# Low parts of one weight in six pieces, and another order of the first angles and the first mix

### Which function is being tuned?

```python
# decayed linear attention, B=4, H=8, S=768, D=48; the state is complex, the output its real part
for t in range(S):
    S_re, S_im = ar * S_re - ai * S_im + k_t v_t, ar * S_im + ai * S_re   # |a| capped at 0.999
    y[:, :, t] = q_t @ S_re
x = y                                   # (B, 768, 384)
theta = x @ w_theta                     # 384 x 384
zr, zi = x * cos(theta), x * sin(theta)
y = w_tok_r @ zr + w_tok_i @ zi         # 768 x 768, over the tokens
u = x + y
x = u + relu(u @ w_ch)
gate = sigmoid(causal_conv(x, conv_w))  # 5 taps
out = (gate * (x @ w_val)) @ w_out
```

### What was edited?

The subtraction that makes the low parts of `wtr` is cut from two pieces into six, one for each token chunk, and moved from the end of phase 1 on VectorE into the first angles (`first_trig`). The first half of the angles uses banks 0, 1, 6 in place of 6, 7, 0, and waits for the token copies only ahead of its third chunk. ScalarE does the first two angles and the first rounding of z ahead of the last copy of x. The first mix has its own function: for chunks 0 to 3 all six outputs take their share of a chunk, then the first three outputs go through chunks 4 and 5, and then each of the last three does. Its last output uses bank 3 in place of 6. The other batches keep banks and order.

```diff
-        bTheta = [[banks[i] for i in js] for js in ((6, 7, 0, 3, 4, 5), (0, 6, 7, 6, 7, 1))]
-        bMix = [banks[i] for i in (0, 2, 6, 1, 7, 6)]
+        bTheta = [[banks[i] for i in js] for js in ((0, 1, 6, 3, 4, 5), (0, 6, 7, 6, 7, 1))]
+        bMix = [[banks[i] for i in js] for js in ((0, 2, 6, 1, 7, 3), (0, 2, 6, 1, 7, 6))]
...
             def theta(b, th):
-                if th == 0:
+                if th == 0 and not begins(b):
                     pe.wait_ge(xx_done, b * NC + NC)
...
                     if not later(b):
-                        if c == CH + 1:
+                        if c == CH - 1:
+                            pe.wait_ge(xx_done, NC)
+                        elif c == CH + 1:
                             pe.wait_ge(x_done, B * NC)
...
+            def first_mix(b):
+
+                pe.wait_ge(tfrac, CH)
                 for c in range(NC):
-                    if first and c % CP == 0:
-                        pe.wait_ge(wrl_done, c // CP + 1)
+                    pe.wait_ge(wrl_done, c + 1)
+                    if c % CP == 0:
                         pe.wait_ge(wil_done, c // CP + 1)
...
+                    z_of(b, c)
+                    for i in range(KT):
+                        mix_step(b, i, c)
+                    if c == 0:
+                        pe.wait_ge(tfrac, CH + 1)
+                    if c < NC - 2:
+                        for i in range(KT, U):
+                            mix_step(b, i, c)
+                for i in range(KT, U):
+                    for c in range(NC - 2, NC):
+                        mix_step(b, i, c)
...
                 high_wti(1)
                 high_wtr(1)
+                angle_tables()
+                trig(0, 0)
+                trig(0, 1)
+                high_z(0, 0)
                 copy_x(b, c + 2)
...
                 tokens_x(4)
                 tokens_x(5)
-                low_wtr(0)
-                low_wtr(1)
...
-            def low_wtr(j):
-                dve.wait_ge(wrh_done, j + 1)
-                rows = slice(j * CP, (j + 1) * CP)
-                nc.vector.tensor_tensor(wtrl[:, rows, :], wtr[:, rows, :], wtrh[:, rows, :].bitcast(F32),
+            def low_wtr(c):
+                dve.wait_ge(wrh_done, c // CP + 1)
+                nc.vector.tensor_tensor(wtrl[:, c, :], wtr[:, c, :], wtrh[:, c, :].bitcast(F32),
                                         ALU.subtract).then_inc(wrl_done, 1)
...
+            def first_trig():
+
+                turns(0, 0)
+                turns(0, 1)
+                low_wtr(0)
+                zs(0, 0)
+                turns(0, 2)
+                low_cos(0, 0)
+                zs(0, 1)
+                turns(0, 3)
+                low_cos(0, 1)
+                low_wtr(1)
+                zs(0, 2)
+                low_cos(0, 2)
+                turns(0, 4)
+                turns(0, 5)
+                low_wtr(2)
+                zs(0, 3)
+                low_cos(0, 3)
+                low_wtr(3)
+                zs(0, 4)
+                low_cos(0, 4)
+                low_wtr(4)
+                zs(0, 5)
+                low_cos(0, 5)
+                low_wtr(5)
```

More of the change, by code:

```diff
@@ L323, in theta_bank, with mix_bank @@
             return bTheta[0 if begins(b) else 1][c][:, 0:C]
+        def mix_bank(b, i):
+            return bMix[0 if begins(b) else 1][i][:, 0:TH]
         def angle_tiles(b, c):
@@ L641, in mix_step @@
                 th, m = divmod(i, KT)
-                o = bMix[i][:, 0:TH]
+                o = mix_bank(b, i)
                 rows = slice(c * C + m * P, c * C + (m + 1) * P)
@@ L648, in mix_step, with z_of, mix @@
                     last.then_inc(tok_ps, 1)
[L650 to L656, removed]
+            def z_of(b, c):
+                pe.wait_ge(zh_done, b * 2 * NC + 2 * (c + 1))
+                for zl in zl_done:
+                    pe.wait_ge(zl, b * NC + c + 1)
+            def first_mix(b):
+                pe.wait_ge(tfrac, CH)
                 for c in range(NC):
-                    if first and c % CP == 0:
-                        pe.wait_ge(wrl_done, c // CP + 1)
+                    pe.wait_ge(wrl_done, c + 1)
+                    if c % CP == 0:
                         pe.wait_ge(wil_done, c // CP + 1)
[L661 to L665, removed]
+                    z_of(b, c)
[9 more added lines that the diff above has]
+                        mix_step(b, i, c)
+            def mix(b, pending):
+                pe.wait_ge(o_done, b * U - U + KT)
+                pe.wait_ge(tfrac, b * NC + CH + 1)
+                for c in range(NC):
+                    z_of(b, c)
+                    for i in range(KT):
+                        mix_step(b, i, c)
                 for i in range(KT, U):
@@ L722, in batch @@
                 def batch(b, first, pending, more):
-                    mix(b, first, pending)
+                    if first:
+                        first_mix(b)
+                    else:
+                        mix(b, pending)
                     channels(b, first, more)
@@ L1158, in blocks @@
                             copy_xx(b0, c)
-                for th in range(2):
-                    trigs(b0, th)
+                if b0 == 0:
+                    trig(0, 2)
+                    high_z(0, 1)
+                    high_z(0, 2)
+                else:
+                    trigs(b0, 0)
+                trigs(b0, 1)
                 if b0 == 0:
@@ L1536, in u_sums @@
                     dve.wait_ge(tok_ps, b * U + i + 1)
-                    nc.vector.tensor_tensor(x2_half(i), bMix[i][:, 0:TH], half(xt, i), ALU.add).then_inc(u_done, 1)
+                    nc.vector.tensor_tensor(x2_half(i), mix_bank(b, i), half(xt, i), ALU.add).then_inc(u_done, 1)
             def x2_sums(b, th, ms=range(KT)):
@@ L1658, in blocks @@
             def blocks(b0):
-                trig(b0)
+                if b0 == 0:
+                    first_trig()
+                else:
+                    trig(b0)
                 if b0 == 0:
```

### What does the profiler show before the change?

One profiled execution on the slowest core, in us unless ns is written; L12 is line 12 of the kernel. 1 busy time (PEld: TensorE's weight loads), 2 busy tenths in 40 slices (PEclk: granted clock), 3 DMA queues, 4 the chain that ended last, 5 costly groups with the idle time before them and its releaser, 6 DMA issues.

```text
span 575.2 us, 10108 instructions
## 1 busy us (share of the span) xinstructions
PE 533.1 (93%) x3738; PEld 488.2 (85%) x3738; DVE 398.9 (69%) x598; ACT 347.9 (60%) x576; POOL 226.3 (39%) x196
## 2 busy tenths in 40 slices
PE   1798999999999999979999999999999999999986
PEld 0377777877788788869999989999899999899986
DVE  4889887889888868799416995029981079940592
ACT  7997868778877776737406773236770257732243
POOL 1172151514233342843817533235621375322352
PEclk9899989999999999999999999999999999999989
DMA  9708849090918364010002010120000120101002
GB/s 236 175 10 323 206 166 248 2 248 9 239 42 205 98 151 162 3 42 2 0 1 84 0 42 1 41 83 2 21 21 0 41 82 0 42 0 42 1 0 87
DMA packets 63225, 45.45 MB, mean 79 GB/s; under 512 B 51152, under 2 KB 58064, under 8 KB 62928
## 3 DMA queue, kind: packets, MB, share of 16 engines
q1 hardware_dynamic: 63184, 44.91, 27.4%
HBM read 35.40 MB, written 9.44 MB: 78 GB/s over the span
## 4 chain that ended last, share of the span: by engine, by line
PE 66%; DVE 17%; issue 7%; ACT 7%; POOL 1%; DMA 1%; SPq 0%; DVEq 0%; ACTq 0%; POOLq 0%
PE bank L602 12%; PE bank L603 12%; PE bank L604 12%; PE bank L371 6%; PE bank L383 6%; DVE gate L1556 5%; PE bank L411 4%; PE bank L393 4%; PE bank L416 3%; PE bank L434 2%; PE bank L448 2%; DVE wtrl L1484 2%; PE bank L451 2%; DVE gate L1588 2%; DVE gate L1506 1%
## 5 line engine op out<-in xcount | busy, mean ns | idle before, releaser
L1537 DVE TENSOR_TENSOR x<-bank,xt 128x384 f32<-128x384 f32 x24 | 13.4, 558 | 95.6 <-PE bank L604 95.6
L1740 POOL TENSOR_TENSOR kk<-kk,tb 128x384 f32<-128x384 f32 x21 | 25.6, 1219 | 111.7 <-ACT tb L810 111.4
L383 PE MATMUL bank<-qt,kt 96*128 96x128 f32 x384 | 52.4, 280 | 7.5 <-DVE kt L1289 4.2
L1556 DVE SCALAR_TENSOR_TENSOR gate<-x,cw,gate 128x384 f32<-128x384 f32 x72 | 56.4, 841 | 0.0
L383 PEld LDWEIGHTS bank<-qt,kt 96*128 96x128 f32 x384 | 46.7, 191 | 10.3 <-ACT qt L834 3.8
L1777 POOL TENSOR_TENSOR ul<-x,uh 128x384 fp32r<-128x384 f32 x24 | 23.9, 1017 | 78.5 <-ACT uh L1058 78.5
L602 PE MATMUL bank<-wtrh,zch 128*128 128x384 f32 x144 | 48.5, 337 | 1.1 <-DVE im L1500 0.7
L604 PE MATMUL bank<-wtrh,zcl 128*128 128x384 f32 x144 | 48.1, 334 | 0.0
L602 PE MATMUL bank<-wtih,zsh 128*128 128x384 f32 x144 | 48.1, 334 | 0.0
L603 PE MATMUL bank<-wtil,zsh 128*128 128x384 f32 x144 | 48.1, 334 | 0.0
L604 PE MATMUL bank<-wtih,zsl 128*128 128x384 f32 x144 | 48.1, 334 | 0.0
(11 more groups left out here) (185 smaller groups left out, 1644.1 us busy)
## 6 DMA issues: line engine op xcount, KB each, us to landing
kk<-k_dram SPq DMA_DIRECT2D x8, 576.0 KB, 5.6
qq<-q_dram SPq DMA_DIRECT2D x8, 576.0 KB, 7.7
vv<-v_dram SPq DMA_DIRECT2D x8, 576.0 KB, 6.4
x_dram<-gate SPq DMA_DIRECT2D x16, 288.0 KB, 4.3
xt<-x_dram SPq DMA_DIRECT2D x4, 1152.0 KB, 5.3
re<-a_re_dram SPq DMA_DIRECT2D x7, 576.0 KB, 3.9
im<-a_im_dram SPq DMA_DIRECT2D x7, 576.0 KB, 4.9
wtr<-w_tr_dram SPq DMA_DIRECT2D x1, 2304.0 KB, 9.6
```

Source lines behind the costliest of these rows:

```text
L383: last = nc.tensor.matmul(bA[j][:, n * P:(n + 1) * P], kt[0:D2, cols], qt[0:D2, c % 2, cols], start=True, stop=True)
L1556: nc.vector.scalar_tensor_tensor(half(gatec, i), x2c[:, m, th * TH + n:th * TH + n + TH], cw[:, m, n:n + 1], half(gatec, i), ALU.mult, ALU ...
```

### How fast was the old version?

| what | value |
|---|---|
| time, median of 3 runs | 576.06 us (576.0 to 578.21) |
| the profiled execution: its own time, its span | 577.05 us, 575.2 us |
| TensorE busy, granted clock over the span | 533.1 us (93%), 0.988 |
| VectorE, ScalarE, GpSimd busy | 398.9, 347.9, 226.3 us |
| chain that ended last, by engine | PE 66%, DVE 17%, issue 7%, ACT 7% |
| low parts of the first weight (L1484) on that chain | 2% |
| one angle chunk: VectorE's fractions, ScalarE's three | 0.54 + 0.56 us; 0.52, 0.51, 0.60 us |
| its products (L1506), four of them; one rounding (L1044) | 2.78 us; 0.51 us |
| last copy of x (L849), table load (L771, same kind) | 0.60 us, 1.28 us |
| first mix, step between matmuls | 0.173 us, 216 matmuls |

### What was expected?

The prediction took TensorE to set the end, so the first mix starting at 258.4 in place of 263.2 saves 4.8 us, less a little for stalls: 571.4 us, range 569.8 to 574.2.

### Did it help?

Run time went down by 1.0%.

The changed kernel takes 571.36 us (median of 4, 570.96 to 571.81) against 576.75 us for the kernel before, timed beside it (4 runs, 576.0 to 578.21). The ratio is 0.990, 95% interval 0.9881 to 0.9919: faster by 1.0%.

The account below looks back on a forecast made before the run.

Parts of the forecast that it names:

- The time comes out at 571.4 us: Whole kernel: likeliest time 571.4 us, range 569.8 to 574.2; faster by over 0.5% given a chance of 0.84.
- The wait for the token copies goes (1.20 us): Ahead of the first mix: TensorE's 1.20 us wait for the token copies was counted among what the change could remove.
- The wait for the check (2.74 us) and the slow matmuls behind it go: Second half of the angles: check free at about 247, not 256.58, removing TensorE's 2.74 us wait and the 0.79 clock.
- the change is worth what it takes out of the stretch ahead of that mix: TensorE hardly rests from the first mix on, so the gain is the time removed before it: 4.8 us.
- The first low piece of the weight stands still while GpSimd makes the low parts of the second weight (`wtil`): VectorE among the first angles: held until wtil ends at 251.8, the 0.85 us piece then ends at 252.6.
- The strongest way to the slower side: First low piece held 7.38 us: copy of x at 260.4, mix 3 us late, 579 us; slower given 0.05.
- The last copy of x holds chunk 4 of the angles for 0.5 us: Angles before the first mix: the copy of x ends at 255.2, chunk 3 at 254.7, so chunk 4 waits 0.5 us.
- The later pieces have room: First mix: a chunk of six outputs takes TensorE 6.2 us, VectorE's share some 4 to 5 us.
- The mix starts 4.8 us earlier, and 4.8 us reach the end: First mix starts at 258.4 in place of 263.2; the 4.8 us reach the kernel's end, less a little for stalls.

### Why was the prediction right, and where its argument fell short?

The main cause of the 5.4 us: in the kernel before, VectorE did the low parts of one weight, 9.8 us in two pieces, ahead of two things at once, the check of the decays that TensorE waited for and the first angles' fractions that lead to z. The change takes both out from behind that work: with the pieces among the angles, ScalarE's angles ahead of its last copy of x, and a mix that takes long enough over each chunk for VectorE to bring the next, TensorE goes from the last outputs of the attention into the mix without a wait of note: the stretch from the count of good decays to the first mix fell from 17.33 to 12.01 us, and the mix itself from 38.13 to 37.46 us.

- *The time comes out at 571.4 us.* It was 571.36 us, and that it came so near is partly luck. The prediction took some 4.7 us off 576.06 us; the measured gain was 5.4 us, from 576.75 us.
- *The wait for the token copies goes (1.20 us).* Right. With the old banks and the old wait put back, the wait of 1.20 us returned, the stretch grew by 0.93 us and the kernel took 572.49 us.
- *The wait for the check (2.74 us) and the slow matmuls behind it go.* They went, but the prediction took them for the price of the check. They were not: with the check alone moved ahead of the low halves the kernel took 579.13 us against 576.92, since z was ready no earlier than the mix of the kernel before had started anyway (there its first low part ended at 263.06, and the mix started at 263.20). TensorE waited 4.16 us ahead of the mix instead, and its clock fell to 1.2 GHz (granted 0.50) for 5 us there. The step "the change is worth what it takes out of the stretch ahead of that mix" named one of two chains that ended together; the change cuts both, so the sum held. In the changed kernel the first low part of z was done 2.7 us ahead of the mix, so TensorE's own work is what bounds the stretch there.
- *The first low piece of the weight stands still while GpSimd makes the low parts of the second weight (`wtil`).* Right: the piece took 2.12 us against 0.95 for the others; it began at 249.69 and wtil ended at 250.99. The half that ran beside wtil in the kernel before was held too, 7.38 us against 2.55. With the first angles back on their old banks the piece began only as wtil ended, and took 0.95 us. The Trainium skill, in "SBUF — State Buffer", section "Who interferes with whom", says that a VectorE instruction with two SBUF inputs and a GpSimd instruction that reads SBUF exclude each other, and that the one that started first keeps the port to its end; these rows agree. The strongest way to the slower side, a first piece held 7.38 us, could not come about: the hold is what is left of the GpSimd instruction, and of wtil's 5.18 us only 1.3 were left.
- *The last copy of x holds chunk 4 of the angles for 0.5 us.* Right in kind, mis-sized: the chunk started 0.2 us late. With two halves in place of six pieces this same chain held it 1.64 us, and the mix started 1.60 us later. With the copy put back ahead of the angles on ScalarE the time was 571.36 us, the same.
- *The later pieces have room.* Right. A chunk of six outputs takes TensorE 6.2 us, one of three 3.1, and the low pieces ended 3.4 to 6.3 us apart. With the old order of the mix TensorE waited four times, 0.3 to 0.5 us each, and the kernel took 573.22 us. The room is not the only thing that VectorE's new order needs. Put alone into the kernel before, that order took 576.97 us against 576.68: 3.57 us were won ahead of the mix and 3.54 lost in it, most of them in one wait of 2.10 us for the third low piece and the low clock after it. That piece began 21.58 us after the count of good decays there, but 17.57 us after it in the changed kernel with the old order of the mix. So these 4.0 us come from what else the two differ in: the last copy of x ahead of ScalarE's angles, and the first angles' banks and waits (the bank of the mix's last output, which differs too, is not in use by then). In the changed kernel ScalarE's old order alone has the third piece begin 20.21 us after the count, 2.64 us later, and the old banks and waits alone 17.64 us, 0.07 later. ScalarE's order is thus the larger part, and the rest shows only together with it.
- *The mix starts 4.8 us earlier, and 4.8 us reach the end.* Two terms were mis-sized. Ahead of the mix the gain was 5.32 us: the outputs of the attention took 1.9 us where the prediction had 2.2, and chunk 4 waited 0.2 us where it had 0.5. The gain inside the mix was left at zero, and was 0.67 us, as the kernel before waited at its fourth chunk for z. By the marks on TensorE, from the count of good decays to the end of the first mix, the change is worth 5.99 us, by the timed medians 5.4.

The parts do not add up. Put back one at a time into the changed kernel, the old banks cost 0.93 us by the marks, the old mix order 1.36, the old order on ScalarE 0.44, two halves in place of six pieces 1.60; VectorE's new order alone brings 0.03 of the 5.99. What is open: the mix order, the banks and ScalarE's order were never tried without VectorE's new order. The 0.6 us between marks and medians lies within the spread of the runs before (576.0 to 578.21), and its cause is not shown.

### What carries over to other kernels?

When an engine waits for a small result that stands in another engine's queue behind long work, look at what else stands behind that work before pricing the wait: if a second chain ends at the same moment, freeing one gives nothing, and here cost 0.3%. Cut the long work into pieces that match the consumer's steps, and then give each of the consumer's steps enough of its own work to cover a piece, here by letting six accumulations instead of three share a chunk; that was worth 1.36 us of 5.99. The third engine in the chain counts as well: with the pieces alone, and neither ScalarE's order nor the banks nor the mix changed, the gain was 0.0%.

### What did the runs show of the hardware?

A wait of TensorE is paid twice when the clock falls after it. After a wait of 1.64 us the granted clock stayed at 1.00, but after one of 2.10 us it was 0.56 over the next 3.8 us, after 2.74 us in the kernel before 0.50 from 258 to 261 us, and after 4.16 us 0.50 for 5 us. The length of the wait alone does not tell whether the clock falls. Near the end of the kernel TensorE waits 1.94 to 1.98 us for a low part of z in all eight traces. In four of them, the kernel before and the changed one among them, some 10 matmuls behind that wait start 0.32 us apart; in the other four all keep the full clock. The first row is of the kernel before, the second of the changed kernel with two halves; the last two follow the late wait, in the changed kernel with ScalarE's old order (1.98 us) and with the old banks (1.98 us):

```profile
258.00:261.00 3.00, 3.00 (x11) 3.00 (x11) 2.93 (x7) 3.00 (x8) 0.00 (x0) 0.50 0.08 26
```

```profile
255.00:258.60 3.60, 3.20 (x18) 3.20 (x19) 3.57 (x7) 2.62 (x6) 1.54 (x2) 1.00 0.59 143
```

```profile
547.30:550.30 3.00, 2.90 (x9) 2.94 (x10) 3.00 (x4) 1.45 (x3) 2.29 (x2) 0.51 0.00 0
```

```profile
549.30:552.30 3.00, 2.94 (x17) 2.97 (x18) 3.00 (x4) 1.41 (x3) 2.33 (x2) 1.00 0.00 0
```

At 0.50 the clock is 1.2 GHz, and matmuls of 384 columns started 0.32 us apart in place of 0.173. The Trainium skill, in "TensorE: Matmul & The Clock Gate", section "The HAM clock gate", names 1.2 and 2.4 GHz as the two states that one sees, and the trace agrees: matmuls start 0.32 us apart at a granted clock of 0.50 and 0.173 us apart at 1.00. A mean between them is a stretch that holds some of both. With the check ahead, the mean of 0.75 from 263.2 to 272 us is 0.50 up to 267.4 and 0.98 after it; with VectorE's new order alone, the 0.56 is 0.50 up to 270.7.

The hold between VectorE and GpSimd lasts to the end of the instruction that got in first, so it costs what is left of that one. The same half took 7.38 us when it began 0.2 us into wtil, and 3.73 us when it began 3.9 us into it. In both cases it ended 2.4 us after wtil did, near the 2.55 us that a half takes alone.
